# Unread TensorE products between the slot products and the first tile's first product taken away

### Which function is being tuned?

```python
def _moe_ref(x, w_gate, w_local, w1, w2):        # x: 4 x 576 x 512, E = 8, F = 1024
    ...
    for b in range(B):
        for s in range(S):
            ...                                   # e: the argmax of the logits, or the expert of the token before
            h = np.maximum(x[b, s] @ w1[e], 0.0)
            out[b, s] = p[e] * (h @ w2[e])

def reference(**kwargs):
    attn_out = _attn_ref(**attn_kwargs)
    ...
    x = _moe_ref(x=x, **moe_kwargs)
    return _moe2_ref(x=x, **moe2_kwargs)
```

### What does the change do?

Two calls of `keep_busy` are taken away: sixteen products ahead of the turn of the first tile, and five behind it. The calls elsewhere stay: one during the first loads, six in the routing.

```diff
@@ -884,10 +884,8 @@
                              [(ht_hi[:, k, :], ht_lo[:, k, :], *weights(off, KD * F + k * D, D))
                               for k in range(KF)]).then_inc(y_ready, 1)
 
-            keep_busy(7, ident[:, :], 16)
             turn_x(0, True)
             pe.wait_ge(tables_done, 1)
-            keep_busy(7, ident[:, :], 5)
             live_end = pe.value_load(expert_end[0:1, E - 1:E], min_val=1, max_val=TILES + 1)
             first_product(0)
             pe.wait_ge(probs_done, 1)
```

### Where does the old version spend its time?

How to read it: one execution, slowest core, us unless ns; L and a number is a source line. 1 busy time by engine, 2 the same in 40 slices (tenths; PEclk the granted TensorE clock), 3 DMA queues, 4 the chain that set the end, 5 groups by cost and what they waited for, 6 DMA issues and landing times.

```text
span 680.8 us, 13404 instructions
## 1 busy us (share of the span) xinstructions
PE 662.6 (97%) x4325; PEld 551.6 (81%) x4326; DVE 282.8 (42%) x603; ACT 213.2 (31%) x500; POOL 366.7 (54%) x227
## 2 busy tenths in 40 slices
PE   8999999989999999999999999979999999999997
PEld 6777777687888888888888888857998998998996
DVE  4666666682222331432332322345364076056041
ACT  2555555502221222122122122233533334244212
POOL 3665556147459999999999995988030010000000
PEclk9999999989999999999999999999999999999999
DMA  9998886207934444344443342351121002100102
GB/s 271 331 294 253 262 249 221 54 18 211 334 120 155 139 140 139 125 151 139 139 147 128 127 153 78 98 156 42 40 67 58 16 18 75 47 2 6 58 1 77
DMA packets 59064, 87.41 MB, mean 128 GB/s; under 512 B 5440, under 2 KB 32352, under 8 KB 58912
## 3 DMA queue, kind: packets, MB, share of 16 engines
q1 hardware_dynamic: 40592, 63.43, 29.4%
q10 hardware_dynamic: 14992, 12.16, 5.7%
q0 software_dynamic: 3440, 11.27, 5.6%
HBM read 70.84 MB, written 17.84 MB: 130 GB/s over the span
## 4 chain that ended last, share of the span: by engine, by line
PE 92%; DVE 3%; ACT 2%; issue 1%; DMA 1%; POOL 0%; SPq 0%; ACTq 0%; DVEq 0%; POOLq 0%
PE ps L835 33%; PE ps L825 22%; PE ps L761 6%; PE ps L715 4%; PE ps L729 3%; PE ps L872 3%; PE ps L832 3%; PE ps L836 3%; PE ps L747 2%; PE ps L742 2%; PE ps L823 2%; PE ps L826 2%; PE ps L853 1%; PE ps L1009 1%; PE ps L926 1%
## 5 line engine op out<-in xcount | busy, mean ns | idle before, releaser
L618 POOL TENSOR_TENSOR w_lo<-stage,w_hi 128x1024 f32 x48 | 115.1, 2398 | 8.0 <-POOL w_hi L616 8.0
L616 POOL TENSOR_TENSOR w_hi<-stage,zero 128x1024 f32 x48 | 92.5, 1927 | 6.7 <-PE ps L836 6.7
L825 PE MATMUL ps<-w_lo,w_hi 128*128 128x288 f32 (+1 forms) x252 | 86.0, 341 | 0.0
L835 PE MATMUL ps<-w_lo,ht_hi 128*128 x184 | 72.7, 395 | 0.0
L835 PE MATMUL ps<-w_lo,xt_hi 128*128 x184 | 72.6, 394 | 0.0
L572 POOL TENSOR_TENSOR q_blocks<-q_in,consts_sb 64x576 f32<-64x576 f32 x30 | 42.1, 1402 | 49.5 <-PE ps L747 41.4
L1415 DVE TENSOR_TENSOR xt_lo<-ps,xt_hi 128x512 fp32r<-128x512 f32 x25 | 17.3, 692 | 120.2 <-ACT xt_hi L1095 120.2
L1108 ACT CAST ht_hi<-ps 128x512 fp32r<-128x512 f32 x50 | 26.9, 590 | 125.5 <-PE ps L872 125.5
L825 PE MATMUL ps<-w_hi,w_lo 128*128 128x288 f32 (+1 forms) x189 | 64.6, 342 | 0.0
L825 PE MATMUL ps<-w_hi 128*128 128x288 f32 (+1 forms) x189 | 64.5, 341 | 0.0
L835 PE MATMUL ps<-w_hi,ht_hi 128*128 x161 | 63.7, 396 | 0.0
(11 more groups left out here) (208 smaller groups left out, 1470.3 us busy)
## 6 DMA issues: line engine op xcount, KB each, us to landing
stage<-in_w SPq DMA_DIRECT2D x64, 512.0 KB, 3.6
y_slots<-y_sb ACTq DMA_DIRECT2D x25, 256.0 KB, 2.4
q_in<-in_q_t SPq DMA_DIRECT2D x16, 288.0 KB, 4.1
k_in<-in_k_t SPq DMA_DIRECT2D x16, 288.0 KB, 4.8
v_in<-in_v_n SPq DMA_DIRECT2D x16, 288.0 KB, 6.1
x_rows<-x_sb ACTq DMA_DIRECT2D x16, 288.0 KB, 3.6
out<-out_sb SPq DMA_DIRECT2D x16, 256.0 KB, 2.0
kn_in<-in_k_n SPq DMA_DIRECT2D x16, 240.0 KB, 5.2
```

The costliest lines, as they stand in the source:

```text
L616: nc.gpsimd.tensor_tensor(hi, stage[:, j % HP, :], zero[:, 0:1].broadcast_to([P, PIECE]), ALU.add).then_inc(hi_done, 1)
L618: nc.gpsimd.tensor_tensor(lo, stage[:, j % HP, :], hi.bitcast(F32), ALU.subtract).then_inc(split_done, 1)
L825: nc.tensor.matmul(to, *p, start=False, stop=False)
L835: nc.tensor.matmul(to, *p, start=False, stop=False)
```

### What were the times without the change?

| | |
|---|---|
| time, median of 3 | 682.35 us |
| profiled execution, its own time | 682.51 us |
| its span | 680.8 us |
| mean granted TensorE clock | 0.994 |
| TensorE busy, whole span | 97% |
| TensorE's share of the chain of waits | 92% |
| granted clock, 146 to 147 us | 1.00 |
| granted clock, 147 to 148 us | 0.61 |
| granted clock, each us from 148 to 154 us | 0.50 |
| granted clock, 155 to 165 us | 1.00 |

### What was expected?

Ahead of the first tile TensorE waits for the first gather of x rows; from there it carries the chain to the end. Terms -1.4 +0.5 +2.1 = +1.2 us gave 683.5 us, range 682.0 to 685.4.

### Did it help?

The edit hardly moved the run time (+0.26%).

The change took 685.03 us, the median of 33 runs (682.71 to 689.32), beside 682.9 us of the kernel before in 33 runs taken with them. The ratio is 1.0026, 95% interval 1.0015 to 1.0038: it is slower by 1.8 us (0.0026 x 682.9), within 1.0 and 2.6; the two medians alone lie 2.1 us apart. The profiled execution took 684.17 us with a span of 682.4 us. (The text on the change speaks of six calls of `keep_busy` in the routing; the listing has five there, and one in the first loads.)

A forecast was written before the change was run, and what follows sets the result against it.

The forecast's parts named there:

- A delay of the first product reaches the end whole: From the first product on, TensorE carries the chain of waits (92% of it), so its delay should reach the end whole.
- The unread products held the turn (a gain of 1.4 us): Ahead of the first tile's turn: the sixteen unread products held it about 1.4 us past the first gather's landing.
- the 0.9 us that were forecast: Start of the first product: expected at about 156.2 us instead of 157.13, a gain of 0.9 us.
- The turn itself runs at the low clock (0.5 us more): First tile's turn: with TensorE idle before it, the clock is still low when it runs, 0.5 us more.
- The five behind the turn are in the shadow of the splitting, so their removal frees nothing: Between turn and first product: the five end while xt_hi and xt_lo are made; xt_lo releases the product, so nothing freed.
- The product loses 1.8 to 2.5 us at the low clock (2.1 taken): First product: 4 to 5.5 us until the clock rises, each doing about 0.55 us of full-speed work; 1.8 to 2.5 lost.
- The strong way to slower: First product: clock low throughout, 24 matmuls about 5 us more, less 0.9 gained: +4, 686.4 us; over 0.3% slower 0.22.
- The way to faster: Before the first product: the clock rises by itself, 681.4 us; little likely, faster by over 0.3% given 0.04.

### Why was the prediction right?

**The main cause.** TensorE's clock had fallen to 1.2 GHz during the slot products, before and after the change. With the unread products gone TensorE idled for 4.9 us until the first gather landed and for another 1.6 us ahead of the first product, and the clock stayed at 1.2 GHz until 162.4 us instead of 154.0. So the first product's 24 matmuls, which had run at 0.23 us each, ran at 0.43 us each for most of it, and took 8.17 us from first to last start instead of 5.47. The timed runs fit: the clock averaged over the span was 0.979 to 0.990 with the change (all but one of 35 executions at 0.988 or less) and 0.989 to 0.994 before it.

**A delay of the first product reaches the end whole.** Right: from its last matmul to the end of the span the profiles of both kernels have 517.6 to 518.2 us. The 92% that the forecast gave as TensorE's share of the chain from there on is its share over the whole span.

**The unread products held the turn (a gain of 1.4 us).** Right. Counted from the copy of the slot tokens, which the gather waits for, the turn started 4.11 us after it and not 5.51, and the first product 6.82 us after it and not 7.71, the 0.9 us that were forecast. With eleven unread products for sixteen the turn also started early, at 4.18 us, and the product was then at full pace and 1.0 us early. That kernel's time, 1.0000 times the one before within 0.9986 and 1.0015, neither shows nor excludes the gain.

**The turn itself runs at the low clock (0.5 us more).** Right: 1.12 us for 0.60.

**The five behind the turn are in the shadow of the splitting, so their removal frees nothing.** Right as to what they hold up: with only these taken away, turn to product took 2.19 us, before 2.20. But they are not without effect when the sixteen are gone: with the five alone kept, the clock rose at 158.8 us, the product took 6.58 us and the kernel 1.0007 times the time before (0.9988 to 1.0026). In the profiles either group alone saved most of what the change lost; the timed runs leave that open. The forecast did not ask it.

**The product loses 1.8 to 2.5 us at the low clock (2.1 taken).** The mechanism was right and the size a little small: 2.70 us in one profile and 2.35 in a second. The pace was right: a matmul at 0.43 us for 0.23 is 0.55 of the work in each us, as forecast. The clock rose 6.0 and 5.2 us into the product, where 4 to 5.5 had been taken from the one rise in the trace before. That this distance would be about the same for the product as for the unread products was an assumption, and that it nearly held is in part luck: with all sixteen in place the rise itself came 2.4 to 4.6 us after the copy from one profile to the next. The sum of the terms, -1.4 + 0.5 + 2.7, is the +1.8 us of the profiles, and the timed ratio gives 1.8 too; the forecast had +1.2. The forecast of 683.5 us stood on 682.35 us for the kernel before; by the ratio the change makes 684.1 of that, and the median of 685.03 is 0.4 us inside the range.

**The clock and nothing else.** With the unread products gone and the turn held by a wait to about where it had started before, 5.62 us after the copy, the way from the copy to the product's last matmul was 3.0 us longer, 2.9 of it turn and product at the lower clock, and the kernel took 1.006 times the time before (1.0038 to 1.0083). Filling that time, not its length, is what the sixteen were worth.

**The strong way to slower, the whole product at the low clock,** did not come: even with the turn held by a wait, the clock rose within the product, 5.4 us into it. The price named for it, about 5 us, is a little high: 23 steps of 0.20 us more make 4.5. The way to faster, that the clock rises while TensorE idles, did not come in any profile.

### What carries over to other kernels?

Unread products ahead of a real one have a price and a worth, and both are read from the trace: the time by which they hold the real one past its release, and the clock at which the next dense stretch would start without them. Look at whether the work behind is on the chain: here what followed a stage of 15 us was the same to within 0.6 us in every kernel, so the stage's loss reached the end. Where fillers must run at the low clock anyway, count them at that pace, so that they end when the awaited data lands; here that won 1.0 us in a profile, and the timed runs do not show it.

### What did the runs show of the hardware?

With the same instructions in the routing, the clock's fall and rise did not come at the same place. It rose 2.4, 4.4 and 4.6 us after the copy in three profiles in which all sixteen unread products ran. In six of the eight profiles, those of the change and the second one of before among them, there was an earlier dip as well, among fifteen unread products of the routing (thirty records), which then took 4.46 to 5.16 us instead of 3.53; the first profile of before and that of the held turn had none. The dip cost nothing: from the start of the fifteen to the first slot product took 6.03 to 6.06 us in all eight, since without the dip TensorE waits there, 0.69 us for VectorE and 0.89 us for GpSimd. One profile is thus one draw: the kernel with only the five taken away had a stage 1.1 us shorter in its profile and was not faster in ten runs.

The matmuls of the first product started 0.43 us apart at the low clock and 0.23 us apart at the high one. The Trainium skill (TensorE: Matmul & The Clock Gate, section "Wait — 56ns, not 53.3ns?") gives 426.7 ns between starts of 512-column matmuls at the low clock, which agrees with 0.43 us here, and 215.7 ns at the high one, where this kernel's take 0.23 us.
